# A fused attention and two-MLP kernel: engine lists laid out anew, decay scans joined, and the second MLP's split weights kept in a DRAM scratch

### Which function is being tuned?

```python
# linear attention with a decaying state
for t in range(S):
    kt, vt, rt, wt = (k[:, :, t], v[:, :, t], r[:, :, t], w[:, :, t])
    cur = np.einsum('bhd,bhe->bhde', u[None] * kt, vt)
    y[:, :, t] = np.einsum('bhd,bhde->bhe', rt, state + cur)
    state = wt[:, :, :, None] * state + np.einsum('bhd,bhe->bhde', kt, vt)
# first MLP
h = x @ w_in
e = np.exp(h - h_max)
solu = h * (e / (np.sum(e, axis=-1, keepdims=True) + 1e-09))
ln = (solu - mu) / np.sqrt(var + 1e-06) * g_ln
x = ln @ w_out
# second MLP
gate = 1.0 / (1.0 + np.exp(-(x @ w_gate)))
return gate * (x @ w_val) @ w_out
```

### What was edited?

- The four scans per tile that give g and the four that give q become one scan each, over all pairs; a second operand (g_starts, q_starts), zero but for one column per pair, restarts the product at each pair. GpSimd clears the first column again for each tile after the first two.
- After a block's weights are split in the first group, both parts are stored in DRAM; the later groups load both parts from there, in two transfers a block (768 KB and 384 KB), and do no splitting.
- The first tile's r product moves from VectorE to GpSimd, and decays(1) goes ahead of the lead's loop.
- In the lists, normalise(n) and inverse_deviation go from the end of step n to behind keep_scores of step n + 1 (in the lead one step later too), row_max goes ahead of the state's update in the lead, sum_factors and decay_state move back, and half of w_mid's low parts move behind the lead's loop.

```diff
 def load_raw(i):
-    sp.dma_start(raw[:, i % 2, :], gvo[i % KF2, :, :]).then_inc(raw_loaded[i % 2], 16)
+    sp.dma_start(raw[:, i % 2, :], gvo[i, :, :]).then_inc(raw_loaded[i % 2], 16)
...
+def store_gv(i):
+    if i < KF2:
+        sp.wait_ge(gv_hi_made, i + 1)
+        sp.wait_ge(gv_lo_made, i + 1)
+        sp.dma_start(gv_parts[i, :, :, :], gv_split[:, i % 2, :, :].bitcast(fp32)).then_inc(gv_stored[i % 2], 16)
...
+def load_gv(i):
+    if KF2 <= i < BLOCKS:
+        sp.wait_ge(val_done, i - 1)
+        if i < KF2 + 2:
+            sp.wait_ge(gv_stored[i % 2], nth_load(i - 2))
+        sp.dma_start(gv_split[:, i % 2, :, :].bitcast(fp32), gv_parts[i % KF2, :, :, :]).then_inc(gv_loaded[i % 2], 16)
...
 for n in range(LEAD, STEPS):          # SyncE
-    i0 = PER_STEP * (n - LEAD)
+    i0, i1, i2 = blocks_of(n)
+    store_gv(i1)
+    store_wo(i0)
+    next_raw(i2)
+    load_gv(i2)
     if i0 % KF2 == 0 and i0:
         store_group(i0 // KF2 - 1)
-    next_raw(i0 + 3)
     next_tile(n)
-    next_raw(i0 + 4)
-    next_raw(i0 + 5)
+    store_wo(i1)
+    next_raw(i2 + 1)
+    load_wo(i1)
+    store_gv(i2)
+    store_gv(i2 + 1)
+    load_gv(i2 + 1)
+    load_wo(i2)
+    store_wo(i2)
+    next_raw(i2 + 2)
+    load_gv(i2 + 2)
+    load_wo(i2 + 1)
...
 def keys_and_queries(m):              # GpSimd
...
+    if m + 2 < TILES:
+        pool.wait_ge(kr_ready, m + 1)
+        nc.gpsimd.memset(q_of(p)[0:ROWS, :, 0:1], 0.0).then_inc(w_edges_cleared, 1)
...
 for n in range(LEAD, TILES):          # GpSimd
     if n + 1 < TILES:
+        bonus_diagonal(n + 1)
         keys_and_queries(n + 1)
-        bonus_diagonal(n + 1)
-    inverse_deviation(n)
     if n + 2 < TILES:
         bonus_terms(n + 2)
+    inverse_deviation(n)
...
 def gv_hi_part(i):                    # ScalarE; wo_hi_part, gv_lo_part, wo_lo_part alike
-    if i < BLOCKS:
+    if i < KF2:
...
 def decays(m):                        # VectorE
...
-    for a in range(PAIRS):
-        last = nc.vector.tensor_tensor_scan(g_sb[0:ROWS, a, C - 1::-1], wq[:, a, C:0:-1],
-                                            one.to_broadcast([ROWS, C]), 1.0, ALU.mult, ALU.mult)
-    last.then_inc(g_ready, 1)
+    n = PAIRS * (C + 1)
+    nc.vector.tensor_tensor_scan(g_flat[0:ROWS, ::-1], wq_sb[0:ROWS, p, n:0:-1], g_starts[0:ROWS, ::-1], 0.0,
+                                 ALU.mult, ALU.add).then_inc(g_ready, 1)
...
-    for a in range(PAIRS):
-        last = nc.vector.tensor_tensor_scan(wq[:, a, 1:C], wq[:, a, 1:C],
-                                            one.to_broadcast([ROWS, C - 1]), wq[:, a, 0:1],
-                                            ALU.mult, ALU.mult)
-    last.then_inc(q_ready, 1)
+    nc.vector.tensor_tensor_scan(wq_sb[0:ROWS, p, 0:n], wq_sb[0:ROWS, p, 0:n], q_starts[0:ROWS, :], 0.0,
+                                 ALU.mult, ALU.add).then_inc(q_ready, 1)
...
 for n in range(LEAD):                 # VectorE, the lead
     keep_scores(n)
+    if n >= 2:
+        normalise(n - 2)
     sum_factors(n + 1)
-    decays(n + 1)
...
+    if n >= 1:
+        decays(n + 1)
...
+    if n >= 1:
+        row_max(n - 1)
     x_lo_part(n)
     update_state(n)
-    decay_state(n + 1)
...
     if n == 2:
-        for k in range(KF1):
+        for k in range(KF1 // 2):
             w_mid_lo_part(k)
     if n >= 2:
         lnt_lo_part(n - 2, 0)
         lnt_lo_part(n - 2, 1)
     if n >= 1:
         softmax_times_h(n - 1)
-        normalise(n - 1)
+    decay_state(n + 1)
+normalise(LEAD - 2)
 row_max(LEAD - 1)
+for k in range(KF1 // 2, KF1):
+    w_mid_lo_part(k)
...
 i0, i1, i2 = blocks_of(n)             # VectorE, each later step
 if n < TILES:
     keep_scores(n)
-    if n + 1 < TILES:
-        sum_factors(n + 1)
+if n <= TILES:
+    normalise(n - 1)
+gv_lo_part(i1)
 prod_part(i0)
+wo_lo_part(i0)
 prod_lo_part(i0)
...
 prod_part(i2)
 prod_lo_part(i2)
-if n < TILES:
-    normalise(n)
-gv_lo_part(i2 + 2)
...
-    wo_lo_part(i2 + 1)
...
 def gate_and_value(i):                # TensorE; second_mlp_out alike, with wo_loaded
-    pe.wait_ge(gv_lo_made, i + 1)
+    if i < KF2:
+        pe.wait_ge(gv_lo_made, i + 1)
+    else:
+        pe.wait_ge(gv_loaded[i % 2], nth_load(i - KF2))
```

More of the change, by code:

```diff
@@ L61, in nth_load @@
         return per * (i // 2 + 1)
+    gv_parts = nc.dram_tensor("gv_parts", [KF2, P, 2, GV], fp32).ap()
+    wo_parts = nc.dram_tensor("wo_parts", [KF2, P, 2, DM], fp32).ap()
     ctx = ExitStack()
@@ L73, in attention_and_mlps @@
         consts_set = sem("consts_set")
+        starts_cleared = sem("starts_cleared")
         ident_made = sem("ident_made")
@@ L78, in attention_and_mlps @@
         raw_loaded = [sem("raw_loaded0"), sem("raw_loaded1")]
+        gv_stored = [sem("gv_stored0"), sem("gv_stored1")]
+        gv_loaded = [sem("gv_loaded0"), sem("gv_loaded1")]
+        wo_stored = [sem("wo_stored0"), sem("wo_stored1")]
+        wo_loaded = [sem("wo_loaded0"), sem("wo_loaded1")]
         u_loaded = sem("u_loaded")
@@ L87, in attention_and_mlps @@
         g_ready = sem("g_ready")
-        q_start_ready = sem("q_start_ready")
+        q_starts_ready = sem("q_starts_ready")
+        w_edges_cleared = sem("w_edges_cleared")
         q_ready = sem("q_ready")
         k_ready = sem("k_ready")
-        r_ready_first = sem("r_ready_first")
         kr_ready = sem("kr_ready")
@@ L151, in attention_and_mlps @@
         raw = tensor(ctx, "raw", [P, 2, GV + DM])
[L152 to L155, removed]
+        gv_split = tensor(ctx, "gv_split", [P, 2, 2, GV], fp32r)
+        gv_hi, gv_lo = (gv_split[:, :, part, :] for part in range(2))
+        wo_split = tensor(ctx, "wo_split", [P, 2, 2, DM], fp32r)
+        wo_hi, wo_lo = (wo_split[:, :, part, :] for part in range(2))
         rk_sb = tensor(ctx, "rk_sb", [P, 2, 2, PAIRS, C])
-        wq_sb = tensor(ctx, "wq_sb", [P, 2, PAIRS, C + 1])
+        wq_sb = tensor(ctx, "wq_sb", [P, 2, 1 + PAIRS * (C + 1)])
+        q_starts = tensor(ctx, "q_starts", [P, PAIRS * (C + 1)])
+        g_starts = tensor(ctx, "g_starts", [P, PAIRS * (C + 1)])
         vrk_sb = tensor(ctx, "vrk_sb", [P, 2, HEADS * VZ + 2 * DM])
-        g_sb = tensor(ctx, "g_sb", [P, PAIRS, C + 1])
+        g_flat = tensor(ctx, "g_flat", [P, PAIRS * (C + 1)])
+        g_sb = g_flat[:, :].rearrange("p (a c) -> p a c", c=C + 1)
         kt_sb = tensor(ctx, "kt_sb", [P, PAIRS * ROWS])
@@ L178, in attention_and_mlps @@
         g_ln_sb = tensor(ctx, "g_ln_sb", [P, KF1])
-        ones = tensor(ctx, "ones", [P, 1])
         minus_half = tensor(ctx, "minus_half", [P, 1])
@@ L222, in kn_of, with w_of, q_of @@
             return vrk_sb[:, n % 2, HEADS * VZ + DM:HEADS * VZ + 2 * DM]
+        def w_of(p):
+            return wq_sb[:, p, 1:].rearrange("p (a c) -> p a c", c=C + 1)
+        def q_of(p):
+            return wq_sb[:, p, 0:PAIRS * (C + 1)].rearrange("p (a c) -> p a c", c=C + 1)
         def blocks_of(n):
@@ L235, in load_w @@
                 for h in range(2):
-                    sp.dma_start(rows(wq_sb, h)[:, m % 2, :, 1:], rkw[m, h, :, 2, :, :]).then_inc(w_loaded[m % 2], 16)
+                    sp.dma_start(rows(w_of(m % 2), h)[:, :, 0:C], rkw[m, h, :, 2, :, :]).then_inc(w_loaded[m % 2], 16)
             def load_rk(m):
@@ L261, in next_tile, with store_wo, load_wo @@
                 load_vrk(m)
+            def store_gv(i):
[3 more added lines that the diff above has]
+                    sp.dma_start(gv_parts[i, :, :, :], gv_split[:, i % 2, :, :].bitcast(fp32)).then_inc(gv_stored[i % 2], 16)
+            def store_wo(i):
+                if i < KF2:
+                    sp.wait_ge(wo_hi_made, i + 1)
+                    sp.wait_ge(wo_lo_made, i + 1)
+                    sp.dma_start(wo_parts[i, :, :, :], wo_split[:, i % 2, :, :].bitcast(fp32)).then_inc(wo_stored[i % 2], 16)
+            def load_gv(i):
[4 more added lines that the diff above has]
+                    sp.dma_start(gv_split[:, i % 2, :, :].bitcast(fp32), gv_parts[i % KF2, :, :, :]).then_inc(gv_loaded[i % 2], 16)
+            def load_wo(i):
+                if KF2 <= i < BLOCKS:
+                    sp.wait_ge(out_done, i - 1)
+                    if i < KF2 + 2:
+                        sp.wait_ge(wo_stored[i % 2], nth_load(i - 2))
+                    sp.dma_start(wo_split[:, i % 2, :, :].bitcast(fp32), wo_parts[i % KF2, :, :, :]).then_inc(wo_loaded[i % 2], 16)
             def next_raw(i):
-                if i < BLOCKS:
+                if i < KF2:
                     sp.wait_ge(gv_lo_made, i - 1)
@@ L327, in keys_and_queries @@
                     pool.wait_ge(gap_filled[p], 16)
[L328 to L333, removed]
+                nc.gpsimd.tensor_tensor(k, k, g_sb[0:ROWS, :, 1:C + 1], ALU.mult).then_inc(k_ready, 1)
+                pool.wait_ge(q_ready, m + 1)
+                nc.gpsimd.tensor_tensor(r, r, q_of(p)[0:ROWS, :, 0:C], ALU.mult).then_inc(kr_ready, 1)
+                if m + 2 < TILES:
+                    pool.wait_ge(kr_ready, m + 1)
```

(126 more changed lines are left out.)

6 lines of the change are left out of this document (1 added, 5 removed).

### What does the profiler show before the change?

The page is one execution under the profiler, slowest core; times in us unless marked ns, Lnnn a source line. Parts: engine busy times, 40 slices in busy tenths (PEclk is TensorE's granted clock), DMA queues, the critical chain, the costliest instruction groups (busy, mean ns, idle before and its releaser), DMA issues.

```text
span 877.7 us, 13179 instructions
## 1 busy us (share of the span) xinstructions
PE 794.7 (91%) x5086; PEld 641.3 (73%) x5086; DVE 573.0 (65%) x892; ACT 388.5 (44%) x653; POOL 175.9 (20%) x152
## 2 busy tenths in 40 slices
PE   4665599999999999999999999999999999999998
PEld 4554477778778777787787787877787877887886
DVE  4778837877836778854778754788763776532443
ACT  2143335465433655443554642644542645532433
POOL 3633402222211132210323120321221230000000
PEclk8678789999999999999999999999999999999999
DMA  7452203323312334311534230543330512112231
GB/s 205 133 160 57 58 28 89 107 83 112 112 55 81 94 112 139 104 35 45 157 112 111 71 96 28 147 118 95 93 111 28 148 55 76 61 55 90 81 108 64
DMA packets 31198, 81.40 MB, mean 93 GB/s; under 512 B 3456, under 2 KB 13824, under 8 KB 31136
## 3 DMA queue, kind: packets, MB, share of 16 engines
q1 hardware_dynamic: 31136, 80.56, 30.8%
HBM read 75.83 MB, written 4.72 MB: 92 GB/s over the span
## 4 chain that ended last, share of the span: by engine, by line
PE 82%; DVE 9%; ACT 3%; issue 2%; POOL 1%; DVEq 0%; ACTq 0%
PE turn_ps L782 7%; PE turn_ps L784 7%; PE turn_ps L783 7%; PE out_ps L782 6%; PE out_ps L783 6%; PE out_ps L784 6%; PE gate_ps L782 6%; PE gate_ps L783 6%; PE gate_ps L784 6%; PE val_ps L784 5%; PE val_ps L782 5%; PE val_ps L783 5%; PE turn_ps L799 2%; PE turn_ps L870 2%; DVE scores_sb L585 2%
## 5 line engine op out<-in xcount | busy, mean ns | idle before, releaser
L457 ACT CAST prod_hi<-prod 128x512 fp32r<-128x512 f32 x72 | 44.6, 619 | 183.6 <-DVE prod L672 183.6
L676 DVE TENSOR_TENSOR prod_lo<-prod,prod_hi 128x512 fp32r<-128x512 f32 x72 | 76.5, 1063 | 49.4 <-ACT prod_hi L457 49.4
L659 DVE TENSOR_TENSOR gv_lo<-raw,gv_hi 128x768 fp32r<-128x768 f32 x72 | 82.5, 1146 | 29.9 <-ACT gv_hi L441 29.6
L782 PE MATMUL gate_ps<-y_hi,gv_hi 128*128 128x512 f32 x216 | 90.1, 417 | 1.4 <-DVE y_lo L641 1.4
L782 PE MATMUL out_ps<-prod_hi,wo_hi 128*128 128x512 f32 x216 | 88.2, 408 | 0.1
L783 PE MATMUL gate_ps<-y_lo,gv_hi 128*128 128x512 f32 x216 | 86.9, 402 | 0.0
L784 PE MATMUL gate_ps<-y_hi,gv_lo 128*128 128x512 f32 x216 | 86.6, 401 | 0.0
L783 PE MATMUL out_ps<-prod_lo,wo_hi 128*128 128x512 f32 x216 | 85.9, 398 | 0.0
L784 PE MATMUL out_ps<-prod_hi,wo_lo 128*128 128x512 f32 x216 | 85.7, 397 | 0.0
L782 PE MATMUL val_ps<-y_hi,gv_hi 128*128 128x512 f32 x216 | 84.3, 390 | 0.0
L784 PE MATMUL val_ps<-y_hi,gv_lo 128*128 128x512 f32 x216 | 84.1, 389 | 0.0
(11 more groups left out here) (121 smaller groups left out, 1717.7 us busy)
## 6 DMA issues: line engine op xcount, KB each, us to landing
raw<-in_gvo SPq DMA_DIRECT2D x72, 576.0 KB, 3.7
vrk_sb<-in_vrk SPq DMA_DIRECT2D x24, 640.0 KB, 6.2
rk_sb<-in_rkw SPq DMA_DIRECT2D x48, 192.0 KB, 4.9
wq_sb<-in_rkw SPq DMA_DIRECT2D x48, 96.0 KB, 4.1
out<-out_sb SPq DMA_DIRECT2D x5, 768.0 KB, 4.4
w_in_raw<-in_w_in SPq DMA_DIRECT2D x3, 512.0 KB, 9.0
w_mid_raw<-in_w_mid SPq DMA_DIRECT2D x1, 1536.0 KB, 9.6
out<-out_sb SPq DMA_DIRECT2D x3, 256.0 KB, 2.1
```

The source lines that it names most:

```text
L457: nc.scalar.copy(prod_hi[i % 2][:, :], prod[:, :]).then_inc(prod_hi_ready, 1)
L659: nc.vector.tensor_tensor(gv_lo[:, i % 2, :], raw[:, i % 2, 0:GV], gv_hi[:, i % 2, :].bitcast(fp32), ALU.subtract).then_inc(gv_lo_made, 1)
L676: nc.vector.tensor_tensor(prod_lo[i % 2][:, :], prod[:, :], prod_hi[i % 2][:, :].bitcast(fp32), ALU.subtract).then_inc(prod_lo_ready, 1)
L782: nc.tensor.matmul(out_ap, hi, w_hi, start=first, stop=False)
```

### What were the times without the change?

| | before |
|---|---|
| time, median of 3 runs | 869.59 us (869.17 to 875.84) |
| the profiled execution's own time / its span | 879.71 us / 877.7 us |
| TensorE (PE) busy | 794.7 us, 91% of the span |
| VectorE (DVE) busy | 573.0 us, 65% |
| ScalarE (ACT) busy | 388.5 us, 44% |
| GpSimd (POOL) busy | 175.9 us, 20% |
| ScalarE gv_hi<-raw, 72 times | 59.7 us, 830 ns each |
| VectorE gv_lo<-raw,gv_hi, 72 times | 82.5 us, 1146 ns each |
| ScalarE wo_hi<-raw, 72 times | 36.8 us, 511 ns each |
| bytes on the main DMA queue | 80.56 MB, packets take 30.8% of the 16 engines' time |
| raw<-in_gvo, 576 KB each | 3.7 us from issue to landing |

### Faster or slower?

Faster: a run takes 6.0% less time than it did.

The changed kernel takes 820.82 us (median of 4 runs, 819.84 to 822.19). The kernel before took 872.72 us in the runs taken beside it (869.17 to 878.43). The ratio is 0.9401, 95% interval 0.9338 to 0.9463: 6% faster, about 52 us. The prediction was 840 us, 826 to 857. The kernel before takes near 869 us in some executions and near 878 us in most, and the traced one took 879.71 us, so the traces differ by more than the medians do.

The account below looks back on a forecast made before the run. VectorE was taken to bound the lead and TensorE the steady stage. From 869.6 us, 13 us off the lead and 17 us off the steady stage, with nothing charged for DMA, gave 840 us, 80% range 826 to 857.

Parts of the forecast that it names:

- The bound of each stage: Whole kernel: VectorE bounds the lead, up to about 127 us; TensorE bounds what follows, with 94.7 of 100 us busy.
- The steady stage's term: Steady stage: TensorE's wait for the masked scores returns about 1.2 us in each of 14 to 18 steps, 17 us.
- the forecast's own cap: Steady stage: the 5 us in 100 that TensorE idles limits what can be won there.
- VectorE's list being emptied: Steady stage: with normalise and weight splits no longer ahead of the masked scores, TensorE's waits shrink, 17 us.
- That TensorE does not wait for the splits: Steady stage: gv_lo and gv_hi, 1.15 and 0.83 us a block, go for 60 of 72 blocks, but off the path.
- The lead's sum: Lead: normalising's shorter wait and the joined scans, with later turns of other waits subtracted, make it 13 us shorter.
- 6 us for the scans: Lead: joined scans take 2.7 instead of 4.2 us a tile, about 1.5 us less, over four tiles.
- 9 us for normalising's wait: Lead: normalising's 12.2 us wait for the variance's chain, moved behind the next step's scores, returns about 9 us.
- DMA at no charge: Weight loads: bytes rise from 81 to about 133 MB, a block lands in about 7.5 us, inside its 9 to 10.
- The way to a slower kernel: SyncE's list: split-weight loads queued behind waits come 0.75 us late for 60 blocks, 885 us; chance of slower 0.04.

### Why was the prediction right in direction and 19 us too slow?

The main cause of the measured outcome is the order of VectorE's list in the steady stage. TensorE bounds that stage, and in 14 of 19 steps it stopped for the masked scores (keep_scores), because VectorE had normalise, the wait for its variance and two weight splits ahead of them. Putting just these behind the masked scores in the kernel before took it from 878.15 to 846.84 us. The DRAM scratch has no part in it: the changed kernel without it took 820.76 us, with it 820.82 us.

**The bound of each stage** was read rightly: VectorE in the lead, TensorE behind it. The lead is 14.8 us shorter in the traces (forecast 13), and the steady stage carries the rest.

**The steady stage's term, put at 17 us, was the step that failed; it measured 43.4 us between the traces.** The traced execution of before is a long one, 879.7 us, while the sum started from 869.6. From there to 820.8 us are 48.8 us, which less the lead's 14.8 leave about 34 us for the steady stage (an estimate): still twice the forecast. The mechanism it named, what stands ahead of the masked scores, was right. Its size was wrong for these reasons:

- The wait was 1.68 us in 11 of the 14 steps, 23.1 us in all, and went altogether. The forecast gave back 1.2 us of it in 14 to 18 steps, with no row that said why a part should stay.
- Waits of 7.4 us for the low part of the first MLP's output (y_lo) were left out of the sum; they went too. Together the waits are 30.5 us, and the forecast's own cap, 5 us idle in 100, had room for more than that.
- The granted clock fell to its lower level in five stretches of the traced execution of before and in none of after, 8.5 us. The forecast had no term for it.
- 43.4 - 30.5 - 8.5 leaves 4.4 us, and their cause is open. They are no cost of restarting the matmul stream behind a gap: with normalise and the splits put behind the masked scores a step shrank by 1.75 us (29.58 to 27.83) where its gap of 1.68 went, and that kernel's steady stage, less its waits and withheld clock, took 708.0 us against 708.2 before. With only the lead's lists and the scans changed it took 705.1 us, in the changed kernel 703.7: most of the 4.4 us comes with that part of the change.

**The gain was to come from VectorE's list being emptied,** and the part that empties it of the splits, the scratch, was the wrong part of the change. With the scratch alone and the old order the kernel took 857.8 us: the gap closed in the later groups of tokens, and the first group took longer. In the new order the scratch is unneeded: without it VectorE is 14 us busier in 100, and nobody waits. Moving normalise alone, with the splits left ahead of the masked scores, took 862.7 us, since the split waited 1.64 us for ScalarE instead. That TensorE does not wait for the splits, as the forecast had it, was true by the releaser that the profile names, and false by the list: the splits stood in front of the instruction it named.

**The lead's sum was near and its terms were wrong**, so that it came out is in part luck. It had 6 us for the scans and 9 us for normalising's wait.

- Joining the scans does not bring the 6 us. With the joined scans taken apart again the steady stage began no later (114.3 against 114.9 us). The forecast also added four scans of 0.40 and four of 0.65 us to 4.2 us a tile, where the busy time of its own rows is 10.9 + 18.9 us for eight tiles, 3.7 us each: scans that follow each other overlap. They took 22.2 us in the lead before and take 20.0 now.
- The 9 us for the wait of normalising shrank to about 3: its idle time in the lead's first four turns went from 9.6 to 7.0 us.
- What did shrink is VectorE's busy time up to the start of the steady stage, from 86.3 to 74.2 us, 12.1 of the 14.8 us. The two largest parts of it are that decaying the state went from 2.29 to 0.55 us each (2 times) and normalising from 1.34 us each (5 times) to 0.81 (4 times); beside them a product moved to GpSimd (1.5 us) and some splits left this stretch. Which of the lead's moves did how much was not run apart; that the two sped up because GpSimd no longer worked beside them is argued from the traces only.

**DMA at no charge** held. 130 MB instead of 81 MB went through, up to 277 GB/s between 120 and 140 us, the 768 KB landed in 4.3 us and the 384 KB in 3.5 us at the median, and TensorE never waited for them. The way to a slower kernel that the forecast named, loads of the split weights that come late (885 us), did not happen.

**The scans joined** matter after all, by something that the forecast did not have: taken apart in the changed kernel they cost 7.4 us (828.25 us). GpSimd's product gets in between two of them (3.02 us for the scan of g against 1.22 us joined), and TensorE then waits 3.6 us in all for what VectorE does behind them. That the one brings the other is argued from the trace; GpSimd's old order was not tried with these scans.

### What carries over to other kernels?

When the bounding engine waits for one instruction of another engine in every step, look at what stands ahead of that instruction in its list, and move it behind, before making any of it cheaper: taking work away is worth nothing once it stands where nobody waits. Count such a wait in full, and look for stretches of lower granted clock behind such waits in the profile. And when two changes can each close the same gap, their gains don't add, so test each alone and each left out.

### What did the runs show of the hardware?

VectorE and GpSimd shut each other out for whole instructions. GpSimd's 128x1024 product took 1.89 us before (all 24, 1.887 to 1.902 us; there it was VectorE that waited, with up to 2.30 us for a state decay that takes 0.55 us in the lead of after, and 0.90 to 1.55 us in its steady stage), 2.75 us at the median when the 1.22 us scan ran beside it, and when the scan was in four parts, one of the four took 2.06 us instead of 0.40 us. Normalising, one input from SBUF, took 1.50 us at the median before and 0.81 after, where the trace shows GpSimd at rest at that moment in most steps. The Trainium skill says this in "SBUF — State Buffer", section "SBUF: two separate sides": the pair of ports that the two share is "an **exclusive lock**, not a bandwidth split", for VectorE instructions with two SBUF inputs or in a two-port mode; these numbers agree. What follows for a kernel is that a row of short VectorE instructions can be broken into by one long GpSimd one, and a joined one can't.

TensorE's clock fell only now and then: of the 20 gaps of 0.5 us and more in the steady stage before, five were followed by a stretch at the lower level (1.2 GHz), worth 1.7 us each in the mean: three of the four of 1.49 us and both of over 2 us, none of the eleven of 1.68 us. With the gap of 1.68 us cut to 1.08 us, and those of 1.49 us left as they were, there was none in the profiled execution. That is one execution each. And apart from the clock a gap cost its own length and little more: 0.60 us less of gap gave 0.61 us, 1.68 us less gave 1.75.
